# Linear attention before two expert layers: r times the state on four quarters of TensorE, y over two PSUM banks

**Profiler page.** How to read it: one execution, slowest core, us unless ns; L and a number is a source line. 1 busy time by engine, 2 the same in 40 slices (tenths; PEclk the granted TensorE clock), 3 DMA queues, 4 the chain that set the end, 5 groups by cost and what they waited for, 6 DMA issues and landing times.

```text
span 383.7 us, 10322 instructions
## 1 busy us (share of the span) xinstructions
PE 361.3 (94%) x3278; PEld 351.6 (92%) x3279; DVE 205.2 (53%) x537; ACT 136.9 (36%) x285; POOL 164.3 (43%) x291
## 2 busy tenths in 40 slices
PE   6799999979899999999999998989999999999990
PEld 6789998969899999999999998879999999999990
DVE  3757776696798555555555584755115555154110
ACT  4346667504344111222222242015214555255110
POOL 4887886043355333333333261345434424344311
PEclk9669999989999999999999999699999999999996
DMA  7957991369999111111111502079279996591100
GB/s 249 414 205 272 344 406 56 103 178 365 387 393 345 44 41 41 41 41 41 41 41 41 205 5 47 10 212 359 64 226 346 350 320 230 194 348 54 31 22 17
DMA packets 31472, 68.41 MB, mean 178 GB/s; under 512 B 5525, under 2 KB 21188, under 8 KB 31312
## 3 DMA queue, kind: packets, MB, share of 16 engines
q1 hardware_dynamic: 27696, 57.76, 42.4%
q0 software_dynamic: 3744, 10.23, 8.2%
HBM read 59.15 MB, written 10.14 MB: 181 GB/s over the span
## 4 chain that ended last, share of the span: by engine, by line
PE 85%; DMA 6%; DVE 2%; POOL 2%; issue 1%; ACT 1%; SPq 1%; ACTq 0%; POOLq 0%; DVEq 0%
PE p_h L1254 36%; PE p_o L1276 29%; DMA w_sb<-in_moe_w 3%; PE p_y L1149 3%; PE p_sc L1164 3%; PE p_y L1136 3%; PE p_xt L1231 2%; DMA nat<-in_rkv 2%; PE p_o L1086 2%; PE p_x L1125 2%; PE p_tab L1125 2%; PE p_kv L1115 1%; DMA xg<-x_rows,src_idx 1%; PE p_sl L1198 1%; POOL prod L551 1%
## 5 line engine op out<-in xcount | busy, mean ns | idle before, releaser
L1254 PE MATMUL p_h<-xT,w_sb 128*128 128x128 f32 x1296 | 149.3, 275 | 2.5 <-DMA w_sb<-in_moe_w 1.5
L1254 PEld LDWEIGHTS p_h<-xT,w_sb 128*128 128x128 f32 x1296 | 148.3, 192 | 3.2 <-DMA w_sb<-in_moe_w 1.9
L1018 DVE SCALAR_TENSOR_TENSOR h_lo<-p_h,h_hi 128x512 fp32r<-128x512 f32 x54 | 37.3, 691 | 79.8 <-ACT h_hi L782 78.7
L1035 DVE CUSTOM_DVE_ANT_0 lg_prod<-y_row,wg_all 128x384 f32<-128x384 f32 x112 | 55.7, 552 | 41.7 <-ACT y_row L792 41.6
L1276 PE MATMUL p_o<-w_hi,h_hi 128*128 x216 | 75.2, 348 | 0.0
L1276 PE MATMUL p_o<-w_lo,h_hi 128*128 x216 | 73.0, 338 | 0.0
L1276 PE MATMUL p_o<-w_hi,h_lo 128*128 x216 | 73.0, 338 | 0.0
L782 ACT ACTIVATE h_hi<-p_h 128x512 fp32r<-128x512 f32 x54 | 32.3, 598 | 113.0 <-PE p_h L1254 111.1
L590 POOL TENSOR_TENSOR dst_mark<-zeros 128x1 f32<-128x1 f32 x54 | 14.8, 273 | 107.7 <-DVE y_row L1035 68.5
L868 DVE TENSOR_TENSOR w_lo<-w_raw,w_hi 128x1024 fp32r<-128x1024 f32 x36 | 41.9, 1220 | 7.9 <-ACT w_hi L680 7.1
L1276 PEld LDWEIGHTS p_o<-w_hi,h_hi 128*128 128x128 f32 x216 | 40.6, 188 | 0.1
(11 more groups left out here) (183 smaller groups left out, 378.2 us busy)
## 6 DMA issues: line engine op xcount, KB each, us to landing
w_raw<-in_moe_w SPq DMA_DIRECT2D x12, 1536.0 KB
w_sb<-in_moe_w SPq DMA_DIRECT2D x12, 1536.0 KB
nat<-in_rkv SPq DMA_DIRECT2D x11, 576.0 KB, 9.0
krT<-in_kr_by_dim SPq DMA_DIRECT2D x12, 512.0 KB, 7.9
x_rows<-x_rows SPq DMA_DIRECT2D x12, 192.0 KB, 2.2
out<-zeros SPq DMA_DIRECT2D x1, 2304.0 KB
wg_all<-in_moe_w_gate_by_expert SPq DMA_DIRECT2D x1, 1536.0 KB
xg<-x_rows,src_now POOLq DMA_INDIRECT x27, 3.2
```

What stands on the lines that cost most here:

```text
L1018: stt(h_lo[:, at, :], p_h[n][:, :, :], 0.0, h_hi[:, at, :].bitcast(F32), ALU.max, ALU.subtract).then_inc(h_ready[layer], 1)
L1035: last = nv.tensor_tensor_reduce(out=lg_prod[:, n, :], in0=y_row[par][:, 0:DM], in1=wg2_all[:, e, :], op0=ALU.mult, op1=ALU.add, scale=1.0 ...
L1254: last = mm(p_h[half][:, f, :], w1_sb[place][:, c, col:col + P], xT[:, c, :], start=(c == 0), stop=(c == DC - 1))
```

**Timings so far.**

| what | value |
| --- | --- |
| median of the runs | 383.48 us |
| span of the profiled execution | 383.7 us |
| PE (TensorE matmul) busy in the span | 361.3 us, 94% |
| DVE, ACT, POOL busy in the span | 53%, 36%, 43% |
| 40 to 50 us: busy PE, DVE, ACT, POOL | 10.00, 7.31, 7.04, 8.51 us |
| granted TensorE clock in 10:20, 20:30, then 30 to 80 us | 0.61, 0.70, 1.00 |
| score, 16 instructions, at 19.77 us and at 41.31 us | 2.08 us, 1.09 us |
| y times the eye and gate columns (`rows`), 8 instructions | 1.07 us |
| end of the last `rows` in the chain | 71.78 us |

**Computes.**

```python
for t in range(S):                       # attention, per batch and head
    cur = einsum('bhd,bhe->bhde', u * kt, vt)
    y[:, :, t] = einsum('bhd,bhde->bhe', rt, state + cur)
    state = w * state + einsum('bhd,bhe->bhde', kt, vt)
x = y.transpose(0, 2, 1, 3).reshape(B * S, H * D)
# each expert layer, for its own w_gate, w1, w2
logits = x @ w_gate                      # the first layer adds modality_bias[modality_id]
e_idx = argmax(logits); gate = softmax(logits)[e_idx]
out[mask_e] = gate * (relu(x[mask_e] @ w1[e]) @ w2[e])   # second layer: at most `capacity` rows per expert
```

**Modification.**

`inter` and `values` put the heads of odd pairs into the other half of y's partitions; even and odd pairs write to two PSUM banks. The gate's columns and the eye matrix are laid out to match, so that `rows` still gives the same columns. The bank for that comes from the table `p_tab`, which now lies in y's second bank, and `rows` has one bank, `p_x`, in place of two by turns, apart from the last unit, which uses the bank of the decay table. `values` of unit 0 therefore waits for the copy of the turned table. A register of the weight loader is also clamped at 0.

```diff
-            p_tab = pb("p_tab", [P, HP, T])
-            p_y = pb("p_y", [P, HP, T])
+            p_y = pb("p_y", [P, 2, 512])
+            y_of = lambda g: p_y[:, g % 2, (g // 2) * T:(g // 2 + 1) * T]
...
-            p_xs = [p_x, p_tab]
+            p_tab = p_y[:, 1, :].rearrange("p (g t) -> p g t", t=T)
+            x_of = lambda n: pk_ps if n == NU - 1 else p_x
...
+                sp.reg_alu(free_at, older_end, 0, ALU.max)
+                free = sp.snap(free_at, min_val=0, max_val=NSLOT)
...
-            gp.tensor_copy(eye_wg1[:, :, 0:2 * D].rearrange("p g (j d) -> p g j d", j=2),
-                           ident[:, :].rearrange("p (j d) -> p j d", j=2)[:, :, 0:D].unsqueeze(1).broadcast_to([P, HP, 2, D]))\
-                .then_inc(eye_set, 1)
+            for odd in range(2):
+                for j in range(2):
+                    gp.tensor_copy(eye_wg1[:, odd::2, j * D:(j + 1) * D],
+                                   ident[:, HD * (j ^ odd):HD * (j ^ odd) + D].unsqueeze(1).broadcast_to([P, HP // 2, D]))\
+                        .then_inc(eye_set, 1)
...
             def y_out(n):
-                copy(yT[n % B][0:R, :, :], p_y[0:R, :, :]).then_inc(yT_ready, 1)
+                copy(yT[n % B][0:R, :, :].rearrange("p (q o) t -> p o q t", o=2),
+                     p_y[0:R, :, 0:2 * T].rearrange("p o (q t) -> p o q t", t=T)).then_inc(yT_ready, 1)
...
             def rows(n):
-                wait_pos(pe, x_ready, n - 1)
+                wait_pos(pe, x_ready, n if n < NU - 1 else 0)
                 for g in range(HP):
-                    last = mm(p_xs[n % 2][:, g, 0:2 * D + E], yT[n % B][0:R, g, :], eye_wg1[0:R, g, :], start=True, stop=True)
+                    last = mm(x_of(n)[:, g, 0:2 * D + E], yT[n % B][0:R, g, :], eye_wg1[0:R, g, :], start=True, stop=True)
...
             def inter(n):
                 for g in range(HP):
                     for j in range(2):
                         at = slice(HD * j, HD * j + D)
-                        mm(p_y[rows_of(j), g, :], st[b][at, g, :], rT[b][at, g, :],
-                           start=(g == 0), stop=False, skip_group_check=True)
+                        mm(y_of(g)[rows_of(j ^ (g & 1)), :], st[b][at, g, :], rT[b][at, g, :],
+                           start=(g < 2), stop=False, skip_group_check=True)
...
             def values(n):
+                    wait_pos(pe, k_tab_ready, 1 - n)
...
                 for g in range(HP):
-                    for j in range(2):
+                    for half in range(2):
+                        j = half ^ (g & 1)
                         h = 2 * g + j
-                        last = mm(p_y[rows_of(j), g, :], nat[q][:, 2 * W + h * D:2 * W + h * D + HD], sc[b][:, j, g, :],
-                                  start=(n < B and g == 0), stop=(g == HP - 1), skip_group_check=True)
+                        last = mm(y_of(g)[rows_of(half), :], nat[q][:, 2 * W + h * D:2 * W + h * D + HD], sc[b][:, j, g, :],
+                                  start=(n < B and g < 2), stop=(g >= HP - 2), skip_group_check=True)
```

More of the change, by code:

```diff
@@ L279, in chain_program @@
         pk_ready = sem("pk_ready")
+        pk_in_psum = sem("pk_in_psum")
         pr_ready = sem("pr_ready")
-        pk_in_psum = sem("pk_in_psum")
         powers_turned = sem("powers_turned")
@@ L464, in _ @@
             end_regs = [sp.alloc_register(f"end{e}") for e in range(E)]
-            num, last_end, older_end = (sp.alloc_register(name) for name in ("num", "last_end", "older_end"))
+            num, last_end, older_end, free_at = (sp.alloc_register(name) for name in ("num", "last_end", "older_end", "free_at"))
             def expert(planned, read_layer, read_e):
                 n = sp.snap(num, min_val=1, max_val=2 * E)
-                free = sp.snap(older_end, min_val=0, max_val=NSLOT)
+                sp.reg_alu(free_at, older_end, 0, ALU.max)
+                free = sp.snap(free_at, min_val=0, max_val=NSLOT)
                 for place in range(2):
@@ L706, in rows @@
                 wait_pos(act, x1_written[n % XRING], 16 * (n // XRING))
-                copy(x_rows[n % XRING][:, :].rearrange("p (g x) -> p g x", g=HP), p_xs[n % 2][:, :, 0:2 * D])
-                copy(lg_parts[:, b * (S // T) + c, :, :], p_xs[n % 2][:, :, 2 * D:2 * D + E]).then_inc(x_ready, 1)
+                copy(x_rows[n % XRING][:, :].rearrange("p (g x) -> p g x", g=HP), x_of(n)[:, :, 0:2 * D])
+                copy(lg_parts[:, b * (S // T) + c, :, :], x_of(n)[:, :, 2 * D:2 * D + E]).then_inc(x_ready, 1)
             def y_out(n):
@@ L1178, in _ @@
                     pe.wait_ge(gate_cols_ready, 1)
-                    pe.wait_ge(eye_set, 1)
-                    pe.wait_ge(k_tab_ready, 1)
+                    pe.wait_ge(eye_set, 4)
                 if n >= 2:
@@ L1322, in laid_out @@
     E = gate1.shape[1]
-    by_dim = np.pad(gate1.reshape(H // 2, 2, D, E).transpose(1, 2, 0, 3), ((0, 0), (0, HD - D), (0, 0), (0, 0)))
+    by_head = gate1.reshape(H // 2, 2, D, E).transpose(1, 2, 0, 3)
+    by_head = np.where(np.arange(H // 2)[:, None] % 2, by_head[::-1], by_head)
+    by_dim = np.pad(by_head, ((0, 0), (0, HD - D), (0, 0), (0, 0)))
     by_row = words(inputs["moe_modality_id"]).reshape(-1, T, 2).transpose(1, 0, 2)
```

**Estimate beforehand.** TensorE was taken as the bound at 4.65 us a unit, then a 4.71 us loop; slack 0.8, tail 1.0, first units 0.5 and last product 0.5 sum to 2.8 us saved: 380.7 us, range 379.3 to 382.8.

**Outcome.** The kernel needs nearly the same time, 0.39% less.

The changed kernel took 381.23 us (median of 20 runs, 379.8 to 385.47) beside 383.29 us (median of 20, 381.75 to 384.2) for the kernel before. The ratio is 0.9961, 95% interval 0.9945 to 0.9976: 0.4% faster, 2.1 us by the medians.

A forecast was written before the change was run, and what follows sets the result against it.

The forecast's parts named there:

- TensorE set the unit before, and GpSimd after: Steady attention: TensorE alone bounds at 4.65 us a unit; after its gain, the loop of 4.71 us sets the pace.
- The shortened product: Product of r with the state, in ten units: 0.51 us instead of 1.02, 5.1 us off TensorE's own path.
- The start: First units, where GpSimd still waited for TensorE through VectorE: one shortened product shifts the loop by 0.5 us.
- The slack in the steady units: Steady units: TensorE gains about 0.8 us, 1.06 less 0.06 of drift a unit, before being held to 4.71 us.
- the tail: End of the attention: GpSimd has no k to scale, 1.0 us sooner, and the last unit's product gives 0.5 more.
- the last product: The last unit's own product of r with the state, shortened, gives 0.5 us more.
- ScalarE as the one that would hold TensorE: Steady units: ScalarE, whose diagonal needs the same sum, waits only 1.06 us for TensorE, then holds it to 4.71 us.
- one bank for the rows is free: Rows' bank: costs nothing, since ScalarE empties it before its decay, over 1 us before the next turn.
- The fear of a lower clock: Early units: TensorE's new waits lower its clock, two units cost about 8 us, giving about 388.7 us; slower had 0.06.

The follow-up runs named there:

- the fastest kernel: The changed kernel with r scaled ahead of the sum, products ahead of scaling k, and the first expert's w1 loaded behind the last unit's r, k and v: 376.67 us.

**Why the prediction was right, and where its sum was not.**

The kernel became 2.1 us faster by the medians, 0.4%; I forecast 2.8 us, and 380.7 us where 381.23 were measured. The main cause of the gain is that the product of r with the state runs on four quarters of TensorE: 0.60 us a unit instead of 1.02. With the two banks but without the swapped heads, and so on two quarters, the product took 1.02 us again and the kernel 383.21 us, beside 383.37 for the kernel before. The main cause of its smallness is that GpSimd's loop of 4.72 us a unit holds TensorE, whose own work fell to 4.23. GpSimd scales k between its diagonal and its two bonus products, and then waits 0.67 us for VectorE's sum of them. With only this order changed, the products ahead of scaling k, the changed kernel took 378.07 us; the old one so ordered took 382.1. So freed, the change is worth 4.0 us by these medians, of 6 and 12 executions, and 3.1 us by their traces, in which the last unit's wait for a late load took back the rest of 10 x 0.42 us. With that load moved ahead of a transfer of weights, and r scaled ahead of the sum too, each of the last eight products brought its 0.42: from unit 4's score to the first product behind the attention it took 36.30 us against 39.69.

- That TensorE set the unit before, and GpSimd after, was right. Padding TensorE by 0.23 us in five units lengthened the old kernel's attention by 1.15 us and the changed kernel's by 0.03. One thing I did not see: in the first units GpSimd's order cost the old kernel time too, since reordering alone brought 1.2 us, with steady units unchanged at 4.65 us and unit 2's score 0.96 us sooner behind the landing of unit 1's load.
- The shortened product was put at 0.51 us, half of 1.02. It measured 0.60, so 0.42 saved and not 0.51. Ten of them give 4.2 us, not 5.1.
- The start was put at 0.5 us and is 0.42, one product: unit 2's score began 8.35 and 8.33 us behind the landing of unit 1's load, before and after, and only the product behind it is shorter. (The clock was low there in both traces; in two variants that passed at full clock this unit took 4.65 and 4.23 us.) The slack in the steady units was put at 0.8 us and is 0.65: unit 3's score to unit 10's took 32.59 us before and 31.94 after. The way was as foreseen: 4.23 us for two units, one of 4.63, then 4.71 us at GpSimd's pace.
- The step that failed is the tail. I gave it 1.5 us: 1.0 because GpSimd has no k to scale there, and 0.5 for the last product. From unit 10's score to the first product behind the attention it took 11.75 us before and 10.91 after, 0.84 us. The chain shows why: once GpSimd is through sooner, TensorE is the bound again, and it can win only its own two shortened products, 2 x 0.42. I added what GpSimd gains to a path that GpSimd no longer sets. This one term is 0.66 of the 0.9 us by which the sum was too large. The terms as measured, 0.42 + 0.65 + 0.84 = 1.91 us, meet the 2.1 of the medians.
- I named ScalarE as the one that would hold TensorE. It was VectorE: the score waited 0.41 us for the scaled r, made behind the sum. ScalarE had 0.21 us left and was next: with r scaled ahead of the sum, the product with the state waited 0.33 us for ScalarE's copy, at the same 4.71 us a unit and the same 381.24 us. Both hang on one sum and so on one loop, which is why naming the wrong one did not spoil the forecast; in that the forecast was lucky.
- That one bank for the rows is free holds: with it in all units of the old kernel no steady unit waited; only the last did, for 0.76 us, and there the change uses another bank.
- The fear of a lower clock did not come true. The changed kernel's granted clock is 1.00 in all of 30 to 70 us, in spite of waits of 0.41 us a unit.

The Trainium skill, TensorEngine Tiling (Array Packing), section Tiling Modes, says that different tiles can load weights and multiply in parallel; by the 0.60 us against 1.02 this trace agrees. The same page of the Trainium skill, section Restrictions and Gotchas, says that different row tiles cannot access one PSUM bank simultaneously. The kernel before does not bear this out as stated: its two row halves wrote to one bank of y, in different partitions, and 16 such instructions of 128 columns took 1.02 us, while 8 that fill the array, of 104 columns, took 1.07 us, so the halves did run side by side. Whether four quarters could share one bank was not tried.

**What to carry to other kernels.**

When the bound engine gets faster, read at once the period of every other engine's own loop, its waits for a sum or a flag included: here 4.05 us of GpSimd work and 0.67 us of wait made 4.72, just above TensorE's 4.65, and took about half of a saving of 4.2 us. Where such a loop contains a wait, put work that nobody waits for into it; moving one operation brought more (3.2 us) than the change itself (2.1), though in the kernel before the same move brought 1.2. Never add the slack of one engine to the saving of another: at each stage the end moves only as far as the slowest of them lets it.

**What was not expected of the hardware.**

- Four quarters did not halve the time of two: 38 ns an instruction against 64, where half would be 32. Issuing both even pairs first and the odd ones behind them changed nothing (0.61 against 0.60 us). Why it is not 0.51 stays open.
- With the units at 4.23 us, a load of 576 KB, r, k and v of the last unit, took 11.2 us behind 1536 KB of weights, and held up GpSimd for 1.5 us. With those weights behind it in the queue it took 8.4 us, and the wait was gone.
- TensorE's granted clock fell to 0.50, that is from 2.4 to 1.2 GHz, for a while between 10 and 26 us in nearly every trace, at different times: from 12 to 26 us in the kernel before, where TensorE had waited 3.09 us up to 10.91 and then worked for over 1 us at 1.00, and from 17.5 to 24 us in the changed kernel, in a wait of 3.37 us that ended at 18.64. The one trace without it, of the fastest kernel, shows no wait of TensorE above 1.19 us ahead of 20 us. At half clock the unit behind unit 2's score took 7.50 us, and 4.65 in a variant that passed it at full clock. Whether such a stretch explains the spread of the executions was not measured.
